# The last two weight parts of each next routed expert are split on GpSimd

**Trace summary.** The page is one execution under the profiler, slowest core; times in us unless marked ns, Lnnn a source line. Parts: engine busy times, 40 slices in busy tenths (PEclk is TensorE's granted clock), DMA queues, the critical chain, the costliest instruction groups (busy, mean ns, idle before and its releaser), DMA issues.

```text
span 901.6 us, 13795 instructions
## 1 busy us (share of the span) xinstructions
PE 850.4 (94%) x4578; PEld 719.3 (80%) x4579; DVE 353.4 (39%) x922; ACT 276.5 (31%) x622; POOL 205.7 (23%) x214
## 2 busy tenths in 40 slices
PE   4888887999999999999999999999997999999996
PEld 2555556989989989999899899899886778777775
DVE  4566643222222222222222222223556633544861
ACT  3667760111101101101111011012333544545752
POOL 3545647005005005004014013023112001011010
PEclk9999997999999999999999999999997999999998
DMA  9646409932402303304200005003123626355931
GB/s 204 130 84 120 100 10 365 377 131 75 159 0 97 138 0 120 114 0 147 87 0 0 0 0 186 0 1 105 39 101 106 215 77 200 127 173 175 305 122 45
DMA packets 89949, 99.97 MB, mean 111 GB/s; under 512 B 53102, under 2 KB 53102, under 8 KB 89904
## 3 DMA queue, kind: packets, MB, share of 16 engines
q1 hardware_dynamic: 85360, 88.61, 32.0%
q0 software_dynamic: 2240, 6.58, 1.9%
q10 hardware_dynamic: 2304, 4.23, 1.6%
HBM read 66.94 MB, written 33.26 MB: 111 GB/s over the span
## 4 chain that ended last, share of the span: by engine, by line
PE 84%; DMA 4%; ACT 3%; DVE 3%; issue 3%; ACTq 1%; SPq 1%; POOL 0%; DVEq 0%; POOLq 0%
PE ps L1300 29%; PE ps L1312 29%; PE ps L1424 9%; PE ps L1412 6%; DMA qk<-in_k_dram 3%; PE ps L1183 3%; ACT w_hi L738 2%; PE ps L1167 2%; PE ps L1207 1%; PE ps L1193 1%; PE ps L1401 1%; PE ps L1356 1%; PE ps L1395 1%; DVE sc L916 1%; DMA qk<-in_q_dram 1%
## 5 line engine op out<-in xcount | busy, mean ns | idle before, releaser
L1300 PE MATMUL ps<-xt,w_hi 128*128 (+1 forms) x1008 | 258.5, 337 | 8.8 <-DVE ht_lo L1018 8.8
L743 ACT ACTIVATE ht_hi<-ps 128x384 fp32r<-128x384 f32 x128 | 63.0, 493 | 433.5 <-PE ps L1300 431.2
L1300 PEld LDWEIGHTS ps<-xt,w_hi 128*128 128x128 f32 x1008 | 184.2, 189 | 11.2 <-DVE ht_lo L1018 9.0
L1300 PE MATMUL ps<-xt,w_lo 128*128 (+1 forms) x504 | 169.7, 337 | 0.0
L1312 PE MATMUL ps<-w_hi,ht_hi 128*128 128x512 f32 x384 | 151.1, 393 | 0.0
L1312 PE MATMUL ps<-w_hi,ht_lo 128*128 128x512 f32 x384 | 150.2, 391 | 0.0
L1312 PE MATMUL ps<-w_lo,ht_hi 128*128 128x512 f32 x384 | 150.0, 391 | 0.0
L1018 DVE SCALAR_TENSOR_TENSOR ht_lo<-ps,ht_hi 128x384 fp32r<-128x384 f32 x128 | 71.2, 557 | 187.2 <-ACT ht_hi L743 186.7
L1032 DVE SCALAR_TENSOR_TENSOR y<-ps,pn,y 128x512 f32 (+1 forms) x96 | 72.1, 751 | 183.1 <-PE ps L1312 183.1
L614 POOL TENSOR_SCALAR w_hi<-raw 128x4096 fp32r<-128x4096 f32 x7 | 25.4, 3626 | 320.6 <-PE ps L1312 316.0
L1300 PEld LDWEIGHTS ps<-xt,w_lo 128*128 128x128 f32 x504 | 95.3, 189 | 0.0
(11 more groups left out here) (154 smaller groups left out, 999.7 us busy)
## 6 DMA issues: line engine op xcount, KB each, us to landing
raw<-in_moe_w_dram SPq DMA_DIRECT2D x48, 1024.0 KB, 6.5
sorted_x<-fill SPq DMA_DIRECT2D x8, 3096.0 KB, 17.3
xs<-sorted_x ACTq DMA_DIRECT2D x16, 258.0 KB, 2.7
qk<-in_k_dram SPq DMA_DIRECT2D x16, 192.0 KB, 3.8
qk<-in_q_dram SPq DMA_DIRECT2D x16, 192.0 KB, 4.2
v_own<-in_v_dram SPq DMA_DIRECT2D x16, 192.0 KB, 3.0
v_near<-in_v_dram SPq DMA_DIRECT2D x16, 120.0 KB, 3.0
v_near<-in_v_dram SPq DMA_DIRECT2D x16, 40.0 KB, 3.0
```

The lines of the kernel that those rows point to most:

```text
L743: a_.activation(ht_hi[:, f, :], ps[:, f % 2, 0:CH], ACT.Relu).then_inc(h_hi, 1)
L1300: last = t_.matmul(ps[:, f % 2, 0:CH], w[hf][:, d, fc], x_flat[:, x], start=(d == 0 and z == 0), stop=(d == DT - 1 and z == 2))
```

**Timings so far.**

- time, median of 3 runs: 905.37 us (903.15 to 905.76)
- profiled execution, its own time: 903.29 us
- its span: 901.6 us
- mean granted TensorE clock: 0.986
- PE busy in the span: 850.4 us (94%)
- ACT, DVE, POOL busy: 276.5, 353.4, 205.7 us
- `w_hi` parts on ACT, L738: 60, 1052 ns each
- `w_lo` parts on DVE, L1013: 60, 1220 ns each
- share of the chain that ended last: PE 84%, ACT 3%, DVE 3%, POOL 0%

**Reference program.**

```python
def _moe2_ref(x, w_gate, w_output_gate, w1, w2):   # x 1536x512, w1 8x512x1024, w2 8x1024x512
    logits = x @ w_gate
    e_idx = np.argmax(logits, axis=1)
    ...
    for e in range(E):
        mask = e_idx == e
        if not mask.any():
            continue
        h = np.maximum(x[mask] @ w1[e], 0.0)
        ye = h @ w2[e]
        out[mask] = gate_w[mask, None] * eom[mask, e, None] * ye
    return out
```

**Modification.** POOL splits parts 6 and 7, high and low, in the first tile of each expert that has a next one, once the output rows of the previous tile are written and before it waits for the tile's own output. ACT and DVE split parts 0 to 5. Expert 0's own second weights are split as before. Two semaphores are added, and the waits on the low parts count six parts for each expert in place of eight; PE and SyncE wait for POOL's parts separately.

```diff
@@
+    pooled_hi = sem("pooled_hi")
+    pooled = sem("pooled")
@@
     PARTS = 8
+    POOLED = 2
+    LONE = PARTS - POOLED
+
+    def split_by(e, i):
+
+        return i + 1 if isinstance(e, int) and e == 0 else e * LONE + POOLED + i + 1
+
@@ def load_routed
                 if not first:
-                    wait_apart(sp, wr_lo, PARTS * e - PARTS + 2 * h + 2)
+                    wait_apart(sp, wr_lo, split_by(e - 1, 2 * h + 1))
...
                 if not first:
-                    wait_apart(sp, wr_lo, PARTS * e - PARTS // 2 + 2 * h + 2)
+                    if h == 0:
+                        wait_apart(sp, wr_lo, split_by(e - 1, LONE - 1))
+                    else:
+                        wait_apart(sp, pooled, (e - 1) * POOLED)
@@ POOL
-        def tile(s, _):
+        def split_late(e, par, j):
+
+            src, hi, lo = weight_part(par, LONE + j)
+            wait_apart(pool, wr2_in[1], 16 * e + 16)
+            g_.tensor_scalar(hi, src, 1.0, 1.0, ALU.mult, ALU.mult).then_inc(pooled_hi, 1)
+            wait_apart(pool, pooled_hi, (e - 1) * POOLED + j + 1)
+            g_.tensor_tensor(lo, src, hi.bitcast(F32), ALU.subtract).then_inc(pooled, 1)
+
+        def tile(s, parts):
             wait_apart(pool, out_written, s * 16 + 16)
             pool.sem_inc(rows_free, 1)
+            for part in parts:
+                part()
             pool.wait_ge(yr_scaled, s + 1)
@@
-            routed_tiles(pool, e, tile)
+            routed_tiles(pool, e, tile, [lambda j=j: split_late(e + 1, 1 - par, j) for j in range(POOLED)] if more else ())
@@ ACT
-            routed_tiles(act, e, tile, [lambda i=i: part_hi(e + 1, 1 - par, i) for i in range(PARTS)] if more else ())
+            routed_tiles(act, e, tile, [lambda i=i: part_hi(e + 1, 1 - par, i) for i in range(LONE)] if more else ())
@@ DVE
-            dve.wait_ge(wr_hi, PARTS * e + i + 1)
+            dve.wait_ge(wr_hi, split_by(e, i))
@@
-            routed_tiles(dve, e, tile, [lambda i=i: part_lo(e + 1, 1 - par, i) for i in range(PARTS)] if more else ())
+            routed_tiles(dve, e, tile, [lambda i=i: part_lo(e + 1, 1 - par, i) for i in range(LONE)] if more else ())
@@ PE
-                wait_apart(pe, wr_lo, PARTS * (e + 1))
+                wait_apart(pe, wr_lo, e * LONE + PARTS)
+                if not (isinstance(e, int) and e == 0):
+                    wait_apart(pe, pooled, e * POOLED)
@@
-            wait_apart(pe, wr_lo, PARTS * e + DT)
+            wait_apart(pe, wr_lo, DT if isinstance(e, int) and e == 0 else split_by(e, DT - 1))
```

**Predicted.** PE was taken to set the routed stage's pace, broken by ACT only at an expert's start. A gain of about 0.65 us against 0.4 us of waits gave -0.2 us; forecast 905.0 us, range 902.8 to 906.8.

**After the run.** New time over old: 1.0328, so slower.

| | before | after |
|---|---|---|
| time, median of 4 runs | 905.57 us (903.15 to 906.6) | 937.07 us (929.04 to 943.41) |
| ratio, 95% interval | | 1.0328 (1.0283 to 1.0372) |
| profiled execution, its span | 901.6 us | 932.5 us |
| mean granted TensorE clock | 0.986 | 0.976 |

The slowest run after, 943.41 us, counts as slow: the ratio is of the other runs, the median of all four.

A forecast was written before the change was run, and what follows sets the result against it.

The forecast's parts named there:

- Parts 6 and 7 matter only in experts of one tile, and their removal is worth some 0.65 us: Single-tile experts: scaled output starts 6.84 us after the second product, not 7.17; two such experts gain about 0.65 us.
- One more wait on PE costs 0.4 us in all: Each later tile, before the second product: one more PE wait, estimated 0.03 us for 14 tiles, 0.4 us.
- POOL needs about 7 us for its two parts and ends before the output is scaled: First tiles: POOL's parts take 2 x (1.05 + 2.42) us within some 13 us of waiting, so should end in time.
- The sum, -0.2 us: Whole kernel: 0.65 us gained in single-tile experts against 0.4 us of added PE waits, no measurable change.
- outside case: First tiles: POOL's traffic slows DVE's parts 0 and 1; 0.6 us lost in each of seven, 909.5 us.
- DVE's slack: First tiles: the 0.50 us that DVE idles before the first hidden low half, taken as room for slowing.

**Why the prediction was wrong.**

The main cause: while POOL runs an operation on its weight parts, DVE's copies and casts and its operations with two inputs in SBUF, the weight parts among them, wait for that operation's end, and POOL's operations wait for DVE's weight parts. DVE does its work in program order, so in the first tile of an expert the second hidden low half (the low part of half of the turned hidden layer, which PE's second product needs) stands behind delayed copies and weight parts. PE stood 13.2 us for hidden low halves, where it had stood 0.4; 12.3 of it were for the second halves in experts 1 to 4. This is shown from two sides. With every wait of the change kept and POOL's operations cut to 32 columns, the kernel, which leaves parts 6 and 7 unsplit, took 903.94 us, 1.0004 of the time before (0.9992 to 1.0017). With POOL's operations at full width on a tile that nobody waits for, it took 933.11 us, 1.034 of the time before, against 1.0328 for the change itself.

Point by point:

- *Parts 6 and 7 matter only in experts of one tile, and their removal is worth some 0.65 us.* The beginning of the step held: with POOL's operations cut to 32 columns the scaled output of expert 4's one tile started 6.85 us behind the second product in place of 7.17. Its end, that the next expert starts sooner by as much, did not: ACT's next weight part came 2.38 us behind that output in place of 2.06. From expert 3's last output to this part it was 16.54 us in both kernels. The term was worth nothing that these traces show. That kernel's stage took 207.08 us in place of 207.33, but 0.31 us of this fell in expert 0, which has three tiles.
- *One more wait on PE costs 0.4 us in all.* It costs nothing that can be seen: PE's waits for hidden low halves are 0.4 us in all with it and without it, and the outputs of two later tiles of one expert come 12.82 us apart in both kernels.
- *POOL needs about 7 us for its two parts and ends before the output is scaled.* The 7 us were read from parts that POOL split while DVE did little. Beside DVE a high part took up to 2.09 us in place of 1.05, and a low part up to 3.36 in place of 2.4; in the first tiles of experts 1 to 6 the two parts took 8.6 to 10.6 us. POOL was still done before the output was scaled in five of seven first tiles, and PE waited for it 0.2 us in all.
- *The sum, -0.2 us.* This is the step that failed: it held no term for DVE. The prediction named the slowing of DVE only as its outside case, with 0.6 us in each of seven first tiles, and looked for it in weight parts 0 and 1, ahead of the first hidden low half. That half has an input in PSUM and was not stretched: 0.68 to 0.69 us in all tiles. DVE's idle time in front of it stayed at 0.44 us or more in six of seven first tiles. Only in expert 4 did the outside case show: parts 0 and 1 took 3.20 us in place of 2.36, and PE waited 0.35 us for that half. The delay that counts came behind it. The two copies of the row data (two columns), 0.16 us each, took up to 2.29 and 2.15 us, the pair of weight parts behind them 3.2 to 4.5 us in five first tiles, in place of 2.36, and so the second half was late. Where POOL was made to start only behind the second half, the kernel took 910.39 us, and most of the loss was gone.
- *At the routing tables, ahead of expert 0's tiles, nothing was expected.* POOL finds the weight parts ready there and splits while DVE works out the routing tables. A compare of 0.23 us and a cast of 0.17 took 2.42 and 2.24 us, and PE waited 5.5 us in the first tile. With POOL held until the tables were written, the first output came 4.4 us sooner, but the rest of the stage was slower in that execution, so its share of the whole is open.

A second loss rides on the first. Behind most of PE's long waits the granted clock falls. In the changed kernel, the stretch in which PE waits in expert 1's first tile and the one after it (us; busy us of PE, PEld, DVE, ACT, POOL; granted clock, DMA share, GB/s):

```profile
754.60:760.70 6.10, 1.87 (x11) 1.31 (x10) 5.96 (x6) 2.98 (x4) 4.28 (x3) 1.00 0.35 122
760.70:765.30 4.60, 4.60 (x13) 3.65 (x14) 2.88 (x4) 0.00 (x0) 0.00 (x0) 0.63 0.81 242
```

PE was busy for 1.87 of 6.10 us at the full clock; then the mean granted clock was 0.63, and its single products took 0.63 us in place of 0.39, as at the lower of the two levels, 1.2 GHz. The twelve products took 4.60 us, where they take 2.80 elsewhere; the same shows behind the waits in experts 2 and 4 (4.46 and 4.62 us), together 5.3 us of the 26. It does not follow every such wait: behind the one in expert 3, 2.13 us where expert 2's was 2.12, the granted clock stayed at 1.00 and the twelve products took 2.8 us. What tells the two apart is open.

The trace of the kernel before had the sign. In its attention, DVE's scaling of two columns takes 0.165 us at the median and 0.577 at most, and the long ones stand beside a low part on POOL. One of them (timeline before):

```profile
85.20 0.63 POOL L578 TENSOR_TENSOR w_lo<-raw,w_hi 128x205 fp32r<-128x205 f32 x1
...
85.28 0.57 DVE L923 TENSOR_SCALAR rinv<-rsum 128x2 f32<-128x2 f32 x1
```

Both end within 0.02 us of each other, at 85.83 and 85.85. All seven that took over 0.2 us end within 0.03 us of a low part on POOL. The prediction read means of groups and DVE's slack, and not the longest of a group.

The Trainium skill states a rule for this hold-up in "SBUF — State Buffer", section "Who interferes with whom": GpSimd's ports are DVE's second pair, a DVE copy in a mode that uses both pairs, or a DVE operation with two inputs in SBUF against a GpSimd one that reads SBUF, contends for them, and whichever issues first holds them for its whole instruction. The runs here agree: the copy of two columns took up to 2.29 us, the half with one input in PSUM did not wait, and with POOL's operations cut into quarters the longest copy fell to 0.75 us. That kernel took 917.03 us, so more than half of the loss went.

**What to carry to other kernels.**

Work moved from DVE to POOL isn't free because POOL is idle: what counts is which of DVE's operations run at that time, and what stands behind them in DVE's program order. A small DVE copy in front of something that PE needs can pay nearly the whole length of POOL's instruction (2.29 of 2.38 us here), so POOL's long instructions belong where DVE works from PSUM or rests, or are cut short. Both were tried here: started behind the second hidden low half, POOL's work cost 7 us, cut into quarters 13.7, and as the change has it some 31. Such a hold-up is found ahead of time by the longest of a group of small DVE operations, beside POOL's timeline.

**What the runs showed of the hardware that was not expected.**

- DVE and POOL take turns by whole instructions: a DVE copy of 128x2 took 2.29 us beside a POOL operation of 2.38 us, and both ended within 0.03 us. POOL pays too: its high parts of 1.05 us took up to 2.09, low parts of 2.4 us up to 3.36.
- Not every DVE operation is held: the hidden low halves, with an input in PSUM, took 0.68 to 0.69 us in all 30 cases, and a reduction of 128x96 in SBUF 0.25 us with POOL busy and without. ACT's high parts stayed at 1.05 us.
- The changed kernel's time spreads more than that of the kernel before: 929.04 to 939.92 us in three of its four runs, against 901.61 to 908.93 in all runs of the kernel before. The turns fall otherwise in each kernel's trace, but what differs between executions of one kernel no trace here shows.
